# Expert rows that stay in processing order up to the output of a routed attention block

**Trace summary.** One profiled execution on the slowest core, in us unless ns is written; L12 is line 12 of the kernel. 1 busy time (PEld: TensorE's weight loads), 2 busy tenths in 40 slices (PEclk: granted clock), 3 DMA queues, 4 the chain that ended last, 5 costly groups with the idle time before them and its releaser, 6 DMA issues.

```text
span 1091.4 us, 16546 instructions
## 1 busy us (share of the span) xinstructions
PE 1005.6 (92%) x5930; PEld 823.9 (75%) x5931; DVE 460.2 (42%) x793; ACT 258.8 (24%) x407; POOL 182.1 (17%) x133
## 2 busy tenths in 40 slices
PE   5788935899999999997499999999999999999998
PEld 4677834788888888886388888888878888888886
DVE  6444663212212222211665454554545545455444
ACT  2223314122211221121122222222222222222221
POOL 3020240677100540000930100100100010000000
PEclk9878976999999999999699999999999999999999
DMA  9999955433411241110310110110001011001000
GB/s 213 235 263 292 293 197 190 178 131 132 160 44 46 84 149 48 38 48 22 113 39 1 39 39 1 39 40 1 12 28 39 1 39 39 1 1 39 1 1 38
DMA packets 30836, 90.41 MB, mean 83 GB/s; under 512 B 4928, under 2 KB 4928, under 8 KB 30784
## 3 DMA queue, kind: packets, MB, share of 16 engines
q1 hardware_dynamic: 15888, 46.61, 15.6%
q0 software_dynamic: 9216, 33.03, 8.9%
q10 hardware_dynamic: 5680, 10.01, 2.4%
HBM read 66.31 MB, written 23.33 MB: 82 GB/s over the span
## 4 chain that ended last, share of the span: by engine, by line
PE 50%; DVE 1%; DMA 0%; issue 0%; ACT 0%; POOL 0%; POOLq 0%
PE psA L1078 8%; PE psA L1079 8%; PE psR L1093 8%; PE psA L1080 8%; PE psR L1092 8%; PE psR L1094 8%; PE psG L1067 1%; DVE gx L1148 1%; DVE g L1173 0%; DMA gx<-ys,slot_all 0%; DVE gxl L1152 0%; POOL gx L1035 0%; DVE g L1170 0%; DVE g L1175 0%; DVE staging L1161 0%
## 5 line engine op out<-in xcount | busy, mean ns | idle before, releaser
L1078 PE MATMUL psA<-gxh,W 128*128 128x512 f32 x384 | 154.8, 403 | 4.4 <-DVE g L1175 2.9
L1080 PE MATMUL psA<-gxh,W 128*128 128x512 f32 x384 | 152.8, 398 | 0.9 <-issue 0.9
L1079 PE MATMUL psA<-gxl,W 128*128 128x512 f32 x384 | 153.3, 399 | 0.0
L1092 PE MATMUL psR<-W,gh 128*128 128x512 f32 x384 | 152.1, 396 | 0.0
L1093 PE MATMUL psR<-W,gh 128*128 128x512 f32 x384 | 152.0, 396 | 0.0
L1094 PE MATMUL psR<-W,gl 128*128 128x512 f32 x384 | 151.9, 396 | 0.0
L1129 ACT ACTIVATE g<-g 128x512 f32<-128x512 f32 x96 | 60.7, 632 | 293.3 <-DVE g L1170 293.3
L1170 DVE TENSOR_SCALAR g<-psA 128x512 f32<-128x512 f32 x96 | 66.3, 691 | 134.9 <-PE psA L1080 134.5
L814 PE MATMUL psH<-W,xh 128*128 x216 | 89.8, 416 | 7.0 <-DVE xl L923 3.5
L1177 DVE TENSOR_TENSOR gl<-g,gh 128x512 fp32r<-128x512 f32 x96 | 66.6, 694 | 67.0 <-ACT gh L1131 67.0
L885 ACT ACTIVATE h<-psH 128x512 f32<-128x512 f32 x54 | 32.3, 598 | 249.9 <-PE psH L816 249.9
(11 more groups left out here) (162 smaller groups left out, 1299.6 us busy)
## 6 DMA issues: line engine op xcount, KB each, us to landing
qk_in<-in_qk SPq DMA_DIRECT2D x48, 384.0 KB, 12.7
v_win<-in_v SPq DMA_DIRECT2D x48, 260.0 KB, 11.2
staging<-in_moe_w POOLq DMA_DIRECT2D x10, 1024.0 KB, 5.8
rows<-xs SPq DMA_DIRECT2D x28, 256.0 KB, 2.6
ys<-y ACTq DMA_DIRECT2D x26, 256.0 KB, 2.0
out<-staging SPq DMA_DIRECT2D x24, 256.0 KB, 2.0
staging<-in_moe_w_in POOLq DMA_DIRECT2D x4, 1024.0 KB, 6.2
staging<-in_moe_w_out POOLq DMA_DIRECT2D x4, 1024.0 KB, 5.8
```

The lines of the kernel that those rows point to most:

```text
L1078: nc.tensor.matmul(psA[f % 2][:, :], w_in_at(0, kk, f), xh[j][:, kk, :], start=(kk == 0), stop=False)
L1079: nc.tensor.matmul(psA[f % 2][:, :], w_in_at(0, kk, f), xl[j][:, kk, :], start=False, stop=False)
L1080: last = nc.tensor.matmul(psA[f % 2][:, :], w_in_at(1, kk, f), xh[j][:, kk, :], start=False, stop=(kk == KD - 1))
L1092: nc.tensor.matmul(psR[t][:, :], gh[f % 4][:, rows], w_out_at(0, f), start=(f == 0), stop=False)
```

**Starting point.**

- time, median of 3 runs: 1094.78 us (1083.11 to 1097.08)
- profiled execution: its own time, its span: 1093.02 us, 1091.4 us
- PE busy: 1005.6 us, 92% of the span
- PEld busy: 823.9 us, 75%
- DVE busy: 460.2 us, 42%
- ACT busy: 258.8 us, 24%
- POOL busy: 182.1 us, 17%
- mean granted TensorE clock: 0.956 of full speed
- DMA: 90.41 MB in 30836 packets, mean 83 GB/s

**Reference program.**

```python
x = attention(q, k, v, mem_k, mem_v)                 # 3072 tokens x 512
logits = x @ w_gate + modality_bias[modality_id]     # 8 experts
e_idx = np.argmax(logits, axis=1)
gate_w = softmax(logits)[np.arange(N), e_idx]
for e in range(8):                                   # F = 1024
    mask = e_idx == e
    h = np.maximum(x[mask] @ w1[e], 0.0)
    out[mask] = gate_w[mask, None] * (h @ w2[e])
h = out @ w_in                                       # 2048
g = np.where(h > 0.0, h, np.exp(np.minimum(h, 0.0)) - 1.0)
return g @ w_out
```

**Modification.** A row of `xs` becomes 514 numbers wide: the 512 of the token, its gate and its token number, which VectorE writes into the row before it is scattered. The experts copy the two tags aside when a row is loaded, multiply the item's result by the gate as they take it out of PSUM, and store 513 numbers a row (result and token number) at the item's first row in a dense order without padding. An item's padding rows are overwritten by the next item's store, so a store waits until the one before it has landed. The third block then needs no gather: SyncE loads 512 contiguous rows a group, the first of them inside the second block, and no scaling; the results are scattered to `out` by token number with indirect transfers that GpSimd issues. The zero fill of unused items and the table of slots in token order fall away.

```diff
-            def weights(b):
-                at = slice(b * TPB, b * TPB + TPB)
+            def tag(b):
+                of_x = slice(b % 2 * TPB, b % 2 * TPB + TPB)
+                c.link(nc.vector.tensor_copy(x[:, of_x, D + 1], token[:, b * TPB:b * TPB + TPB]))
                 dve.wait_ge(exp_ready, b + 1)
-                c.link(nc.vector.tensor_copy(chosen_all[:, at, :], chosen[:, :, 1:TPB + 1].rearrange("p e t -> p t e")))
                 c.link(nc.vector.tensor_reduce(lsum[:, :], le[:, :, :], AX.X, ALU.add))
                 c.link(nc.vector.tensor_scalar(lsum[:, :], lsum[:, :], EPS, None, ALU.add))
-                c.link(nc.vector.reciprocal(gate_all[:, at], lsum[:, :]))
+                c.link(nc.vector.reciprocal(x[:, of_x, D], lsum[:, :]))
...
                 if g >= LOGIT_LAG and (g - LOGIT_LAG) % TPB == 0:
                     choose((g - LOGIT_LAG) // TPB)
+                    tag((g - LOGIT_LAG) // TPB)
                 if g >= RANK_LAG and (g - RANK_LAG) % TPB == 0:
                     place((g - RANK_LAG) // TPB)
-                    weights((g - RANK_LAG) // TPB)
...
             # experts, SyncE
+            sp.wait_ge(y_stored, 16 * GROUP_ITEMS)
+            sp.dma_start(gx[:, :, :], ys[0:GROUP * P, :].rearrange("(t p) d -> p t d", p=P)).then_inc(gx_loaded, 16)
+            wait_alone(sp, y_stored, items * 16, sp_seen)
...
             # experts, ScalarE
                 act.wait_ge(y_ready, i + 1)
-                act.dma_start(ys[bass.ds(i * P, P), :], y[j][:, :]).then_inc(y_stored[j], 16)
+                act.wait_ge(id_ready, i + 1)
+                dst = act.value_load(item_dst[0:1, bass.ds(i, 1)], min_val=0, max_val=N_TOK)
+                act.dma_start(ys[bass.ds(dst, P), :], y[j][:, :]).then_inc(y_stored, 16)
...
             # experts, VectorE
+                nc.vector.tensor_copy(tags[:, bass.ds(2 * i, 2)], rows[j][:, D:ROW]).then_inc(tags_ready, 1)
...
-                nc.vector.tensor_copy(y[j][:, :], psY[j][:, :]).then_inc(y_ready, 1)
+                nc.vector.tensor_scalar(y[j][:, 0:D], psY[j][:, :], tags[:, bass.ds(2 * i, 1)], None, ALU.mult).then_inc(y_ready, 1)
+                nc.vector.tensor_copy(y[j][:, D:D + 1], tags[:, bass.ds(2 * i + 1, 1)]).then_inc(id_ready, 1)
...
             # last layer, SyncE
-            sp.sem_inc(res_free, GROUP)
-            with sp.Fori(0, N_GROUPS) as n:
-                for t in range(GROUP):
-                    sp.wait_ge(res_ready, GROUP * n + t + 1)
-                    sp.dma_start(out[bass.ds((n * GROUP + t) * P, P), :], res[t]).then_inc(res_stored[t], 16)
...
+            with sp.Fori(1, N_GROUPS) as n:
+                wait_alone(sp, turned, GROUP * n, sp_seen)
+                wait_alone(sp, ids_ready, n, sp_seen)
+                sp.dma_start(gx[:, :, :], ys[bass.ds(n * (GROUP * P), GROUP * P), :].rearrange("(t p) d -> p t d", p=P)).then_inc(gx_loaded, 16)
...
             # last layer, GpSimd
-            def gather(slots_of, t):
-                nc.gpsimd.indirect_dma_start(
-                    out=gx[t][:, :], out_offset=None, in_=ys[0:N_ITEMS * P, :],
-                    in_offset=bass.IndirectOffsetOnAxis(ap=slots_of[:, t:t + 1], axis=0)).then_inc(gathered[t], 16)
-            for t in range(GROUP):
-                gather(slot_all, t)
+            def store(n, j):
+                for t in range(GROUP):
+                    wait_alone(pool, res_ready, GROUP * n + t + 1, pool_seen)
+                    nc.gpsimd.indirect_dma_start(
+                        out=out[:, :], out_offset=bass.IndirectOffsetOnAxis(ap=ids[j][:, t:t + 1], axis=0),
+                        in_=res[t], in_offset=None).then_inc(res_stored[t], 16)
...
             # last layer, VectorE
-                dve.wait_ge(gathered[t], 16 * (n + 1))
-                nc.vector.tensor_scalar(gx[t][:, :], gx[t][:, :], gate_all[:, bass.ds(n * GROUP + t, 1)], None, ALU.mult).then_inc(scaled, 1)
...
+                nc.vector.tensor_copy(ids[j][:, :], gx[:, :, D]).then_inc(ids_ready, 1)
```

More of the change, by code:

```diff
@@ L34 @@
 SPARE = E * REGION
+ROW = D + 2
 N_ITEMS = (N_TOK + E * (P - 1)) // P
@@ L44 @@
 N_GROUPS = N_TILES // GROUP
+GROUP_ITEMS = GROUP + E
 PIECE = 2048
@@ L112, in attention_and_routing @@
     xs = dram["xs"]
-    slot_all, gate_all = keep["slot_all"], keep["gate_all"]
+    item_dst = keep["item_dst"]
     item_row, item_rank = keep["item_row"], keep["item_rank"]
@@ L137, in attention_and_routing @@
         row_inv = [sb(f"row_inv{j}", [P, HEADS]) for j in range(2)]
-        x = sb("x", [P, X_BUFS, D])
+        x = sb("x", [P, X_BUFS, ROW])
         xT = [sb(f"xT{j}", [P, KD, P]) for j in range(2)]
@@ L165, in attention_and_routing @@
         slot_now = sb("slot_now", [P, N_TILES], I32)
-        row_all = sb("row_all", [P, N_TILES])
-        chosen_all = sb("chosen_all", [P, N_TILES, E])
+        row = sb("row", [P, TPB])
+        token = sb("token", [P, N_TILES])
         n_e = sb("n_e", [P, E])
@@ L174, in attention_and_routing @@
         tiles_end = sb("tiles_end", [P, E])
-        shift = sb("shift", [P, E])
-        shift_all = sb("shift_all", [P, N_TILES, E])
-        shift_t = sb("shift_t", [P, N_TILES])
+        it_dst = sb("it_dst", [1, TABLE])
         used = sb("used", [1, E])
@@ L187, in attention_and_routing @@
         it_row = sb("it_row", [1, TABLE])
-        rest_f = sb("rest_f", [1, 1])
         rank_id = sb("rank_id", [1, E, E])
@@ L288, in _ @@
                            allow_small_or_imprecise_dtypes=True).then_inc(pool_consts, 1)
+            nc.gpsimd.iota(token[:, :], [[P, N_TILES]], base=0, channel_multiplier=1,
+                           allow_small_or_imprecise_dtypes=True).then_inc(pool_consts, 1)
             nc.gpsimd.iota(item_id[:, :, :], [[1, TABLE], [0, E]], base=0, channel_multiplier=0,
@@ L294, in _ @@
                            allow_small_or_imprecise_dtypes=True).then_inc(pool_consts, 1)
-            pool.wait_ge(pool_consts, 11)
+            pool.wait_ge(pool_consts, 12)
             for j in range(2, NBUF):
@@ L479, in biases @@
                         s.link(nc.vector.tensor_tensor(bias[:, :, :], bias[:, :, :], bias_part[:, :, :], ALU.add))
-                dve.wait_ge(pool_consts, 11)
+                dve.wait_ge(pool_consts, 12)
             def shift_scores(g):
@@ L509, in divide @@
                     dve.wait_ge(scattered[g % X_BUFS], 16 * (g // X_BUFS))
-                nc.vector.tensor_tensor(x[:, g % X_BUFS, :].rearrange("p (b h d) -> p b h d", b=2, d=HD), outs[:, :, :, 0:HD],
+                nc.vector.tensor_tensor(x[:, g % X_BUFS, 0:D].rearrange("p (b h d) -> p b h d", b=2, d=HD), outs[:, :, :, 0:HD],
                                         row_inv[j2][:, :].rearrange("p (b h) -> p b h", b=2).unsqueeze(3).to_broadcast([P, 2, HEADS // 2, HD]), ALU.mult).then_inc(x_ready, 1)
@@ L542, in place @@
                 c.link(nc.vector.tensor_tensor(slot_e[:, :, :], slot_e[:, :, :], chosen[:, :, 1:TPB + 1], ALU.mult))
-                c.link(nc.vector.tensor_reduce(row_all[:, at], slot_e[:, :, :].rearrange("p e t -> p t e"), AX.X, ALU.add))
+                c.link(nc.vector.tensor_reduce(row[:, :], slot_e[:, :, :].rearrange("p e t -> p t e"), AX.X, ALU.add))
                 c.link(nc.vector.tensor_copy(chosen[:, :, 0], earlier[:, :, TPB]))
-                nc.vector.tensor_copy(slot_now[:, at], row_all[:, at]).then_inc(slots_ready, 1)
+                nc.vector.tensor_copy(slot_now[:, at], row[:, :]).then_inc(slots_ready, 1)
                 dve.wait_ge(slots_ready, b + 1)
-            def weights(b):
-                at = slice(b * TPB, b * TPB + TPB)
+            def tag(b):
+                of_x = slice(b % 2 * TPB, b % 2 * TPB + TPB)
+                c.link(nc.vector.tensor_copy(x[:, of_x, D + 1], token[:, b * TPB:b * TPB + TPB]))
                 dve.wait_ge(exp_ready, b + 1)
-                c.link(nc.vector.tensor_copy(chosen_all[:, at, :], chosen[:, :, 1:TPB + 1].rearrange("p e t -> p t e")))
                 c.link(nc.vector.tensor_reduce(lsum[:, :], le[:, :, :], AX.X, ALU.add))
                 c.link(nc.vector.tensor_scalar(lsum[:, :], lsum[:, :], EPS, None, ALU.add))
-                c.link(nc.vector.reciprocal(gate_all[:, at], lsum[:, :]))
-                assert c.count == ROUTE_STEPS * (b + 1)
+                c.link(nc.vector.reciprocal(x[:, of_x, D], lsum[:, :]))
             shift_scores(0)
@@ L571, in _ @@
                     choose((g - LOGIT_LAG) // TPB)
+                    tag((g - LOGIT_LAG) // TPB)
                 if g >= RANK_LAG and (g - RANK_LAG) % TPB == 0:
                     place((g - RANK_LAG) // TPB)
-                    weights((g - RANK_LAG) // TPB)
             take_logits(BATCH - 1)
             choose(BATCH - 1)
+            tag(BATCH - 1)
             take_ranks(BATCH - 1)
             place(BATCH - 1)
-            weights(BATCH - 1)
+            assert c.count == ROUTE_STEPS * BATCH
             c = Chain(dve, tables)
@@ L606, in _ @@
```

(110 more changed lines are left out.)

**Outcome.** Change in run time: +0.64%.

The changed kernel is slower: 1098.89 us (median, 1090.31 to 1106.39) against 1089.80 us for the kernel before, timed beside it, a ratio of 1.0064 with a 95% interval of 1.0040 to 1.0087. The profiled execution took 1094.23 us with a span of 1092.6 us; it is one of the quicker ones, and the traced execution of the kernel before (1093.02 us) one of its slower ones, so the two traces show where the time went, but differ by less than the medians.

What follows compares the result with a forecast made beforehand. TensorE was taken to bound the kernel nearly everywhere the change acts. The passage's 12 us less 2 for ELU steps, 3 for the end and 1 for routing gave 6 us, so 1088 us, range 1075 to 1100.

Steps and rivals of the forecast that it cites:

- The passage from the experts to the dense layer: Between the last expert and the dense layer: without gathers and scalings, the dense layer starts some 12 us sooner.
- later steps give 2 us back: In the dense layer: more ELU steps run beside GpSimd's splits, where one subtraction took 3.50 us, costing about 2 us.
- The routing adds 1 or 2 us: Ahead of the experts: VectorE waits for ScalarE's exponent before the next tile, 1 or 2 us, entered as 1.
- its sentence on the slower end: Exponent waits cost some 3 us in each of three batches, wider rows and last stores about 6: 1103 us; chance 0.05.
- The end: Last stores: indirect transfers land slower than direct ones and GpSimd issues four one after another, about 3 us later.
- the experts would lose nothing: Among the experts: extra tag copies and the wait for the store before are short beside an item, worth about nothing.

**Why the prediction was wrong.**

It forecast 1088 us, 6 us less than the 1094.78 us measured before it, and the kernel became 0.64% slower than the kernel before, timed beside it.

The passage from the experts to the dense layer was right to 2 us. The prediction said that the dense layer starts 12 us sooner after the last expert, since the gathers and scalings go, and that later steps give 2 us back; the trace shows 10.2 us sooner, and the dense layer after it 1.5 us shorter, not longer. The slow subtractions beside GpSimd's splits that were to cost these 2 us are there (2.58, 3.26 and 3.27 us); why the layer is shorter all the same isn't shown.

The step that failed is "The routing adds 1 or 2 us, since VectorE now waits for ScalarE's exponent before the next tile", as the whole price of the change ahead of the experts. The wait was real, 1.9 and 3.1 us for two of the batches, and it didn't matter: with the two tags written two tiles later, behind an exponent long done, the kernel was no faster (1.0125 of the time before); three kernels that kept the wait, of 1.3 to 4.3 us in all, and had other rows lost nothing, and a second trace of the changed kernel, at 1.0080, shows no such wait. What costs is the row. With two numbers added a row of the scattered buffer is 2,056 bytes, a multiple of 8 only, and in the crowded stretch before the first expert the zero fills land in 5.4 and 6.8 us instead of 3.2 and 3.9, the last six scatters in 6.2 instead of 4.0, and the first weights, queued beside them, in 11.0 instead of 7.5. From the last scatter to the first load of rows it took 14.3 to 16.3 us in all five traces with such rows and 9.2 to 10.2 us in all six with rows of 2,048, 2,112 or 2,304 bytes. This is the main cause of the measured outcome: with rows of 2,048 bytes the changed kernel went from 1.0064 and 1.0080 of the time before to 0.9998, with rows of 2,112 bytes to 1.0010 and with rows of 2,304, which move more, to 0.9991. Whether the start of such a row or its odd end costs, and why, stays open. The prediction had the wider rows only in its sentence on the slower end, at 6 us together with the last stores; its sum has no term for them.

The ratios of these kernels carry one doubt: 32 unused bytes in SBUF raised the kernel before, whose rows are 2,048 bytes, to 1.0060, and no stage of its trace shows where. The 5 to 7 us in the stretch before the first load are free of that doubt, since they went with the rows in every trace.

The Trainium skill, in "DMA: Bandwidth & Descriptors", section "How a descriptor splits into AXI transactions", says of reads that a descriptor which doesn't start at a multiple of 256 bytes begins at the boundary below it, and that the bytes fetched in vain still cost. By that rule, counted out for rows laid end to end from such a multiple (an estimate), each row of 2,056, of 2,112 and of 2,304 bytes takes nine transactions, so that the three would cost about the same; here rows of 2,112 bytes took 9.9 us and those of 2,304 bytes 10.2, against 14.3 to 16.3. The rule doesn't account for the difference; in these runs it lies between rows that are a multiple of 8 bytes and rows that are a multiple of 64.

The end was mis-sized: 3 us were given to four stores issued one after another by GpSimd, and it took 5.3 us more, 10.7 instead of 5.4. The issues came 1.27 us apart and ran 3.5 us past the last copy. With SyncE storing in processing order the end was 5.5 us again.

That the experts would lose nothing failed by a cause not thought of. No wait was added, but each item takes 12.55 us instead of 12.29, about 6 us over 24 items. In the trace of the changed kernel this is hidden: the first result came 28.9 us after the first load instead of 32.1, and the second item took 15.7 us where it took 18.4, part of it at half clock (15.6 to 15.8 us in all traces with the change). Eight unused numbers beside the tags brought an item from 12.53 to 12.34 us, so it goes with where the operands lie in SBUF; the rule behind it wasn't found.

So three losses stand against a gain of 11.7 us: 5 to 7 us ahead of the experts, about 6 among them and 5.3 at the end, for which the sum had 1, 0 and 3 us. Undone one at a time, the rows brought the ratio back by 0.5 to 0.9 per cent, the place of the operands by 0.4 to 0.6 and the stores by 0.3 to 0.4. With rows of 2,112 bytes and operands moved back to multiples of 64 bytes the kernel took 0.9980 of the time before, with an interval of 0.9951 to 1.0010: what the change was worth is then within the noise.

**What to carry to other kernels.**

A few bytes appended to a row change its pitch in device memory, and so every scatter, fill and load of that buffer; try the row rounded up, even where that moves more bytes. Price such a change in the stretch where its transfers are the last to end, not by the bytes that it adds: the rows of `ys`, 2,052 bytes in every kernel with the change, landed in 2.7 to 3.4 us instead of 2.0 as well, but beside items of 12.3 to 12.6 us. When a tensor is added or resized, look also at matmuls far from it: compare the distance of equal steps in the two traces, since a slower step without a wait shows in no list of waits. And time a shift of a few bytes on its own before a difference of half a per cent is put down to anything else: 32 unused bytes in SBUF were worth 0.6% here.

**What the runs showed of the hardware.**

The busy share of the 16 DMA engines in tenths and the rate of the transfers, in 40 slices of the stretch from 150 to 176 us, the kernel before and then the changed one:

```profile
DMA  0000818999999999999988999999988300007591
GB/s 0 0 0 0 340 63 296 372 403 372 334 422 369 381 375 378 407 407 388 287 205 296 410 397 378 441 384 410 422 299 309 145 16 0 0 0 158 217 142 38
```

```profile
DMA  0000000819999998999999999999999999983058
GB/s 0 0 0 0 0 0 0 348 57 348 358 373 320 307 193 215 357 256 335 405 373 370 237 193 174 180 227 174 240 296 384 410 429 422 416 347 145 19 76 313
```

With rows of 2,056 bytes the rate falls to 174 to 240 GB/s for some 5 us in the middle, while the DMA engines stay as busy as in the slices around it.

The pace of matmuls at the full granted clock depended on the build, from 12.28 to 12.55 us for the same matmuls of an item. Shifting all expert operands of the kernel before by 32 bytes left its traced items at 12.28 us; shifting only one side of them in the changed kernel moved them by 0.19 us.
